# Top-32 masked attention and two expert layers: maximum of halves with a PSUM source, scores at the end of a step, lists merged in one tile

**Profiler page.** How to read it: one execution, slowest core, us unless ns; L and a number is a source line. 1 busy time by engine, 2 the same in 40 slices (tenths; PEclk the granted TensorE clock), 3 DMA queues, 4 the chain that set the end, 5 groups by cost and what they waited for, 6 DMA issues and landing times.

```text
span 896.9 us, 13790 instructions
## 1 busy us (share of the span) xinstructions
PE 837.6 (93%) x4795; PEld 703.3 (78%) x4795; DVE 530.6 (59%) x1486; ACT 372.5 (42%) x683; POOL 268.1 (30%) x241
## 2 busy tenths in 40 slices
PE   5799988987999999788999999999999999999998
PEld 4677877874666666656878999889898999899886
DVE  6999999789999999766262533332141412332111
ACT  4666767455876786435254312222030311122010
POOL 5676766338674788212111300000000000000000
PEclk9689999998998999889999999999999999999999
DMA  9520000042345324149361700201011200000001
GB/s 184 135 89 19 13 13 24 1 142 83 118 130 200 130 95 141 36 137 351 138 210 50 271 1 1 94 24 71 1 34 60 94 0 0 0 0 0 35 23 47
DMA packets 56453, 71.69 MB, mean 80 GB/s; under 512 B 33728, under 2 KB 33728, under 8 KB 56384
## 3 DMA queue, kind: packets, MB, share of 16 engines
q1 hardware_dynamic: 50928, 58.78, 19.8%
q0 software_dynamic: 3376, 11.54, 3.8%
q10 hardware_dynamic: 2080, 0.52, 0.3%
HBM read 59.30 MB, written 11.53 MB: 79 GB/s over the span
## 4 chain that ended last, share of the span: by engine, by line
PE 58%; DVE 32%; issue 5%; DMA 2%; ACT 1%; SPq 1%; POOL 1%; ACTq 0%; POOLq 0%
PE bank L1726 17%; PE bank L1728 17%; PE bank L1727 17%; DVE tops L1235 15%; DVE high_left L1239 9%; DVE pair_low L1239 3%; PE bank L1896 2%; DMA w_raw<-in_moe_w_dram 2%; PE bank L1721 2%; DVE pair_high L1225 1%; PE bank L1787 1%; DVE den L1291 1%; ACT w2h L1016 1%; PE bank L1879 1%; DVE tops L1278 1%
## 5 line engine op out<-in xcount | busy, mean ns | idle before, releaser
L1726 PE MATMUL bank<-xT,w1h 128*128 128x384 f32 x384 | 128.9, 336 | 0.6 <-issue 0.6
L1728 PE MATMUL bank<-xT,w1h 128*128 128x384 f32 x384 | 128.5, 335 | 0.0
L1727 PE MATMUL bank<-xT,w1l 128*128 128x384 f32 x384 | 128.4, 334 | 0.0
L1142 ACT ACTIVATE hT<-bank 128x384 fp32r<-128x384 f32 x96 | 46.9, 491 | 194.5 <-PE bank L1728 194.4
L1663 DVE SCALAR_TENSOR_TENSOR hT<-bank,hT 128x384 fp32r<-128x384 f32 x96 | 52.7, 557 | 126.1 <-ACT hT L1142 125.6
L1728 PE MATMUL bank<-w2l,hT 128*128 128x512 f32 x288 | 112.3, 390 | 0.0
L1727 PE MATMUL bank<-w2h,hT 128*128 128x512 f32 x288 | 112.3, 390 | 0.0
L1726 PE MATMUL bank<-w2h,hT 128*128 128x512 f32 x288 | 112.2, 390 | 0.0
L746 POOL TENSOR_TENSOR att<-ex,sc 128x576 f32<-128x576 f32 x70 | 97.9, 1414 | 12.8 <-ACT sc L920 12.3
L1787 PE MATMUL bank<-v_one,attT 128*128 128x65 f32 (+1 forms) x800 | 91.3, 272 | 3.1 <-ACT av L939 2.7
L1787 PEld LDWEIGHTS bank<-v_one,attT 128*128 128x128 f32 (+1 forms) x800 | 84.2, 186 | 12.5 <-issue 8.2
(11 more groups left out here) (300 smaller groups left out, 1605.9 us busy)
## 6 DMA issues: line engine op xcount, KB each, us to landing
w_raw<-in_moe_w_dram SPq DMA_DIRECT2D x84, 512.0 KB, 5.6
q_raw<-in_q_dram SPq DMA_DIRECT2D x18, 128.0 KB, 3.0
v_one<-in_v_dram SPq DMA_DIRECT2D x18, 128.0 KB, 3.1
out_dram<-x_tok SPq DMA_DIRECT2D x9, 256.0 KB, 2.0
w_early<-in_moe_w_dram SPq DMA_DIRECT2D x4, 512.0 KB, 8.2
y_dram<-zero POOLq DMA_DIRECT2D x2, 896.0 KB, 6.7
y_dram<-b_ys POOLq DMA_DIRECT2D x7, 256.0 KB, 4.3
k_raw<-in_k_dram SPq DMA_DIRECT2D x6, 256.0 KB, 4.4
```

What stands on the lines that cost most here:

```text
L1142: nc.scalar.activation(hTh(b)[:, f, :], bank[:, HB + f % 4, 0:BW], ACT.Relu).then_inc(h_high, 1)
L1726: nc.tensor.matmul(dst, high_lhs, high_rhs, start=start, stop=False)
L1727: nc.tensor.matmul(dst, low_lhs, high_rhs, start=False, stop=False)
L1728: return nc.tensor.matmul(dst, high_lhs, low_rhs, start=False, stop=stop)
```

**Old kernel.**

- median of 3 runs: 900.91 us (899.83 to 904.78)
- profiled execution: its time, its span: 898.66 us, 896.9 us
- busy in the whole span: TensorE 837.6 us (93%), VectorE 530.6 (59%), ScalarE 372.5 (42%), GpSimd 268.1 (30%)
- VectorE busy, 40 to 100 us: 59.76 of 60 us
- VectorE busy, 100 to 200 us: 90.21 of 100 us
- VectorE busy, 200 to 300 us: 98.85 of 100 us
- VectorE busy, 300 to 400 us: 86.99 of 100 us
- TensorE busy, 470 to 900 us: 423.12 of 430 us
- chain that ended last: TensorE 58%, VectorE 32%, issue 5%, DMA 2%
- merge of the lists (L1278), mean of 34: 182 ns

**Reference program.**

```python
scores = scale * np.matmul(q, k.transpose(0, 1, 3, 2))
kth = np.partition(scores, -32, axis=-1)[..., -32:-31]       # 32nd largest of a row of 576
scores = np.where(scores >= kth, scores, -1e9)
scores = scores - np.max(scores, axis=-1, keepdims=True)
attn = np.exp(scores)
attn = attn / (np.sum(attn, axis=-1, keepdims=True) + 1e-09)
x = matmul(attn, v)                                          # as 1152 tokens x 512
# first layer: logits = x @ w_gate + modality_bias[modality_id]; one of 8 experts per token,
#   x = gate * (relu(x @ w1[e]) @ w2[e]), hidden width 1024
# second layer: sum over 4 experts of p[:, e] * (relu(x @ w1b[e]) @ w2b[e]), p = normalised domain_probs
```

**Patch.** The maximum of halves is a scalar_tensor_tensor that reads the second half from PSUM and scales it on the way, and the first half from `sc`; TensorE's scores of an even step therefore wait for the maximum of the pair before. TensorE's scores and ScalarE's copy of them go from the beginning of a step to its end. The tile `tops` holds both lists side by side, the minima's in rising order with one very large element behind, and the merge is one minimum reduction over pairs. The denominators' addition of 1e-9 goes from VectorE to ScalarE, for all tiles but the last. Group A's ranks and the steps behind them come one step earlier, and there are fewer unread products: 5 in each of the steps 35, 36 and 37, and none in 38 and 39, where there were 8 in each of 35 to 39.

```diff
@@ -193,7 +193,7 @@
         v_one = [values[b].take(f"v_one{b}", [P, H, KC, W]) for b in range(B)]
         q_raw = keys[1].take("q_raw", [P, H, D])
         q_high = keys[1].take("q_high", [P, H, D], F32R)
-        tops = keys[1].take("tops", [P, 2, 2, 8 * 8])
+        tops = keys[1].take("tops", [P, 2, 2, 9 * 8])
         thr = keys[1].take("thr", [P, 8])
         negmax = keys[1].take("negmax", [P, 8])
 
@@ -249,11 +249,12 @@
         SB, TBK, AVB, MB, TXB = 0, 2, 3, 4, 7
         LAST, SUMS = 0, P
         BIG = 2.0 ** 80
-        TOP, MERGED, LOW = 0, 32, 48
+        SCALE = float(D) ** -0.5 * BIG
+        TOP, LOW, ABOVE, MERGED = 0, 32, 48, 49
         RING, EXR, ATR = 8, 4, 3
         EXP_LAG, TR_LAG, AV_LAG = 2, 5, 6
         STEPS = HEADS + AV_LAG
-        RANKS_AT, TOKENS_AT, A_START, A_STEP, SPREAD = 36, 39, 41, 9, 4
+        PICK_AT, PLACE_AT, RANKS_AT, TOKENS_AT, A_START, A_STEP, SPREAD = 32, 33.2, 35, 38, 40, 9, 4
         RARE = SPREAD + 1
         HB, HTB, YB, XB = 0, 2, 4, 7
 
@@ -344,6 +345,7 @@
         high_made = sem("high_made")
         both_added = sem("both_added")
         low_made = sem("low_made")
+        above_set = sem("above_set")
         top_step = sem("top_step")
         drop_made = sem("drop_made")
         thr_found = sem("thr_found")
@@ -900,7 +902,7 @@
                 if p == g and g >= RING:
                     act.wait_ge(att_made, g + 1 - RING + 1)
                 nc.scalar.activation(sc[:, g % RING:g % RING + 2, cols], bank[:, score_bank(p):score_bank(p) + 2, 0:HS],
-                                     ACT.Copy, scale=float(D) ** -0.5 * BIG).then_inc(sc_copied, 1)
+                                     ACT.Copy, scale=SCALE).then_inc(sc_copied, 1)
 
             def exponent(g):
                 k, r = g // 2, g % RING
@@ -937,6 +939,10 @@
                 if h == 0 and t >= 2:
                     act.wait_ge(x_ready, t - 1)
                 nc.scalar.activation(av[:, t % 2, h, :], bank[:, head_banks(g)[1], SUMS:SUMS + W], ACT.Copy).then_inc(av_copied, 1)
+                if h == H - 1 and t < T - 1:
+                    act.wait_ge(av_copied, g + 1)
+                    act.wait_ge(norm_step, 2 * t)
+                    nc.scalar.activation(den[:, :], av[:, t % 2, :, D], ACT.Copy, bias=1e-9).then_inc(norm_step, 1)
 
             def read_x(t):
                 act.wait_ge(turn_made, turn_use["x", t])
@@ -1045,8 +1051,6 @@
             for p in range(STEPS):
                 clock.now = p
                 high, low = q_at(p)
-                if p < HEADS:
-                    copy_scores(p)
                 if high is not None:
                     read_q(high, "qh", qTh, mixed_h)
                 if low is not None:
@@ -1069,6 +1073,8 @@
                     drop(p - 2 * EXP_LAG + 1)
                 if 0 <= p - EXP_LAG < HEADS:
                     exponent(p - EXP_LAG)
+                if p < HEADS:
+                    copy_scores(p)
                 if p % H == (3 if p < H else 1) and p // H + 1 < T:
                     round_q(p // H + 1)
                 if p == H:
@@ -1200,6 +1206,8 @@
 
             for t in range(SPLIT + 1):
                 key_low(t)
+            nc.vector.memset(tops[:, :, :, ABOVE:ABOVE + 1], -NEG).then_inc(above_set, 1)
+            dve.wait_ge(above_set, 1)
             step = chain(prn_step)
             dve.wait_ge(small_loaded, 64)
             step(nc.vector.tensor_reduce(out=pr_s[:, :], in_=pr[:, :, :], axis=AX.X, op=ALU.add))
@@ -1222,7 +1230,8 @@
                 dve.wait_ge(sc_copied, g0 + 2)
                 if k >= 1:
                     dve.wait_ge(low_made, k)
-                nc.vector.tensor_tensor(pair_high[:, :, :], sc[:, pair, 0:HS], sc[:, pair, HS:S], ALU.max).then_inc(high_made, 1)
+                nc.vector.scalar_tensor_tensor(out=pair_high[:, :, :], in0=bank[:, score_bank(g0 + 1):score_bank(g0 + 1) + 2, 0:HS], scalar=SCALE,
+                                               in1=sc[:, pair, 0:HS], op0=ALU.mult, op1=ALU.max).then_inc(high_made, 1)
 
             def find_thresholds(g0, between, work_beside):
                 k, b, steps = g0 // 2, g0 // 2 % 2, g0 // 2 * 19
@@ -1233,6 +1242,10 @@
 
                 def eight(j, at, rows, counter):
                     nc.vector.max(out=tops[:, b, j, at:at + 8], in_=rows).then_inc(counter, 1)
+                    pause()
+
+                def eight_rising(j, at, rows):
+                    nc.vector.max(out=tops[:, b, j, at + 7:at - 1:-1], in_=rows).then_inc(top_step, 1)
                     pause()
 
                 def without(j, at, rows, left):
@@ -1261,25 +1274,26 @@
                         between[i]()
                 dve.wait_ge(low_made, k + 1)
                 for j in range(2):
-                    eight(j, LOW, pair_low[:, b, j, :], top_step)
+                    eight_rising(j, LOW + 8, pair_low[:, b, j, :])
                 for j in range(2):
                     dve.wait_ge(top_step, steps + 11 + j)
-                    without(j, LOW, pair_low[:, b, j, :], pair_low[:, b, j, :])
+                    without(j, LOW + 8, pair_low[:, b, j, :], pair_low[:, b, j, :])
                 for j in range(2):
                     eight(j, TOP + 24, high_left[:, j, :], top_step)
                 if len(between) > 2:
                     between[2]()
                 for j in range(2):
                     dve.wait_ge(top_step, steps + 13 + j)
-                    eight(j, LOW + 8, pair_low[:, b, j, :], top_step)
+                    eight_rising(j, LOW, pair_low[:, b, j, :])
                 if k + 1 < HEADS // 2:
                     find_high(k + 1)
                 dve.wait_ge(top_step, steps + 18)
-                nc.vector.tensor_tensor(tops[:, b, :, MERGED:MERGED + 16], tops[:, b, :, TOP + 30:TOP + 14:-1], tops[:, b, :, LOW:LOW + 16], ALU.min).then_inc(top_step, 1)
+                nc.vector.tensor_reduce(out=tops[:, b, :, MERGED:MERGED + 17], in_=tops[:, b, :, TOP + 15:ABOVE + 1].rearrange("p j (c i) -> p j i c", c=2),
+                                        axis=AX.X, op=ALU.min).then_inc(top_step, 1)
                 dve.wait_ge(top_step, steps + 19)
                 if g0 >= RING:
                     dve.wait_ge(drop_made, g0 - RING + 2)
-                nc.vector.tensor_reduce(out=thr[:, g0 % RING:g0 % RING + 2], in_=tops[:, b, :, TOP + 31:MERGED + 16], axis=AX.X, op=ALU.max).then_inc(thr_found, 1)
+                nc.vector.tensor_reduce(out=thr[:, g0 % RING:g0 % RING + 2], in_=tops[:, b, :, MERGED:MERGED + 17], axis=AX.X, op=ALU.max).then_inc(thr_found, 1)
 
             def divide(t, heads, k, done):
 
@@ -1287,6 +1301,8 @@
                 cols = slice(heads.start * D, heads.stop * D)
 
                 def first():
+                    if t < T - 1:
+                        return
                     dve.wait_ge(av_copied, t * H + heads.stop)
                     nc.vector.tensor_scalar(den[:, heads].rearrange("p (h o) -> p h o", o=1), av[:, t % 2, heads, D:W], 1e-9, None, ALU.add).then_inc(norm_step, 1)
 
@@ -1551,9 +1567,9 @@
                                             f32(high[:, c * n:(c + 1) * n, :]), ALU.subtract).then_inc(done, 1)
 
             def beside():
-                yield from clock.until(RANKS_AT - 4)
+                yield from clock.until(PICK_AT)
                 yield from pick(GA, 0, TB, 1)
-                yield from clock.until(RANKS_AT - 2.4)
+                yield from clock.until(PLACE_AT)
                 yield from place(GA, 1, clock.until(TOKENS_AT - 2))
                 yield from clock.until(A_START + 4)
                 yield from carry()
@@ -1747,6 +1763,7 @@
                 whole, sums = head_banks(g)
                 if g == HEADS - 1:
                     pe.wait_ge(sc_copied, HEADS)
+                    pe.wait_ge(high_made, HEADS // 2)
                     pe.wait_ge(a_hT_copied, 2 * SPREAD)
                 elif g >= 1:
                     pe.wait_ge(attT_copied, g)
@@ -1768,6 +1785,8 @@
                     pe.wait_ge(turn_read, turn_use["ql", t])
                 if p >= 2:
                     pe.wait_ge(sc_copied, p)
+                    if p % 2 == 0:
+                        pe.wait_ge(high_made, p // 2)
                 pairs = [both for high, low, b in parts for both in ((high, kTh[b]), (low, kTh[b]), (high, kTl[b]))]
                 for j, (query, key) in enumerate(pairs):
                     for i in range(2):
@@ -1884,8 +1903,8 @@
 
             def dense_products(p):
 
-                if p >= RANKS_AT - 1:
-                    return 8
+                if p >= RANKS_AT:
+                    return 5
                 return 3 - 2 * (p // H == SPLIT) - ((p - AV_LAG) // H == SPLIT)
 
             def keep_dense(bk, n):
@@ -1912,14 +1931,14 @@
                 pe.wait_ge(k_split, T)
                 for p in range(H, A_START):
                     yield from clock.until(p)
-                    if p < A_START - 1:
-                        keep_dense(MB + 2, dense_products(p))
```

(8 more changed lines are left out.)

**Outcome.** The kernel now needs 0.9% more time.

The kernel after takes 911.34 us (median of 9 runs, 906.0 to 916.1), against 902.09 us for the kernel before in the same sessions (9 runs, 899.54 to 905.83). The ratio is 1.009, with a 95% interval of 1.0057 to 1.0123. It is slower, by some 9 us. The profiled execution has a span of 910.5 us.

The account below looks back on a forecast made before the run. VectorE was taken to bound the first 360 us, finding top-32 thresholds for 36 pairs of heads. The terms -11 - 6 - 5 + 2 + 3 gave -17 us, so 884 us, range 873 to 895.

Parts of the forecast that it names:

- The maximum gets shorter once one source is in PSUM: VectorE's maximum of halves, first 360 us: without stretching under GpSimd's sum, it falls from 1.14 to 0.82 us a pair.
- That is worth 11 us: VectorE's maximum of halves: 0.32 us saved in each of 36 pairs, 11 us of gain.
- Moving the scores costs 3 us of new waits: Scores behind a step's other products: the move takes nearly all of 4.7 us slack in expert-product steps, adding 3 us.
- den on ScalarE, 6 us: Eight one-element adds of 997 ns leave VectorE for ScalarE: 8 us at most, 6 counted as the reciprocal may wait.
- unread products, 5 us: Steps 35 to 39: 25 fewer products take 11 us off TensorE, of which 5 us come back.
- the merge costs 2 us: On VectorE, a reduction over 68 elements replaces an elementwise minimum: 0.06 us more a pair, 2 us.
- Everything behind attention only shifts: After the first 360 us: the matmuls behind VectorE's stretch only shift with it.
- The slower side: Scores later than the maximum wants, 1 us lost in each of 36 pairs: +14, 915 us; slower given 0.07.

**Why the prediction was wrong.**

The forecast was a gain of 17 us, 884 us in a range of 873 to 895. The median is 911.3 us.

**The main cause.** The kernel went from 902.1 to 911.3 us because the maximum of halves, once it read the second half of the scores from PSUM, held their bank, and because the scores were put at the end of a step to live with that. Either way the scores come late for the next maximum. VectorE, which had been busy 98.85 of 100 us from 200 to 300 us and waited for no copy of scores, now waited 31.3 us for them. With scores at the head of a step and the maximum from SBUF again, and all else of the change kept, the kernel took 895.7 us and that wait was 4.6 us. That is 15.6 us for this one pair of decisions; the rest of the change gave 6.7 us back.

**How the 15.6 us arise.** The late scores use up the slack between TensorE and VectorE. TensorE idled 36.0 us for the mask (31.2 before). At one such place, after 1.55 us of idling, four expert instructions took 3.20 us where they take 1.88 at full clock: the granted clock was 0.58 in that stretch, so TensorE had fallen from 2.4 to 1.2 GHz for most of it. With the scores behind those products the loss goes into VectorE's wait. Four unread products in each such idle time brought the changed kernel from 911.3 to 900.9 us and its clock from 0.944 to 0.966; in the kernel before they gave 0.6 us, and with early scores and the SBUF maximum they cost 2.1 us, both inside the noise. With the filling, late scores and held bank together cost 900.9 - 897.8 = 3.1 us. So, by the medians, the filling takes away 12.5 of the 15.6 us. The Trainium skill, page "TensorE: Matmul & The Clock Gate", section "HAM oscillation — how this bites in real kernels", describes bursts of matmuls that run at half clock after waits for DMAs between them. The trace agrees in part, with 3.20 against 1.88 us behind a wait, but this wait was for GpSimd and lasted 1.55 us, and one of 1.16 us in the kernel before was followed by the full 1.88 us pace.

**What stays open.** How much of the 12.5 us is the clock's in attention can only be bounded from single profiled executions. Up to the last maximum, the two decisions cost 13.1 us as they are (it starts at 368.87 against 355.77 us) and 4.7 us with the filling (363.12 against 358.44). Of these 8.4 us less, 5.8 are a gain of the changed kernel and 2.7 a loss of the other one. From the last maximum to the end, the changed kernel takes 541.6 us, the one with early scores and SBUF maximum 541.7, and with the filling they take 536.3 and 537.6: there the filling gives 4 to 5 us in both orders, so this part of its gain has nothing to do with late scores. Nor does the clock look harmless in the order of before: over 59 runs of the kernel before, time was some 4.6 us shorter for 0.01 more clock, which is a tie and not yet a cause. As an estimate from that slope, a fall from 0.960 to 0.944 alone would be worth 7 us.

**Point by point.**

- *The maximum gets shorter once one source is in PSUM.* Right, and more than I said: 750 ns on average instead of the 820 forecast, from 1141 on average. The Trainium skill, page "SBUF — State Buffer", section "SBUF: two separate sides", calls the pair of ports that VectorE and GpSimd share an exclusive lock, which a VectorE instruction with two SBUF inputs takes against a GpSimd instruction that reads SBUF. The runs agree: the maximum took 0.74 us alone and 1.72 us started 0.32 us behind GpSimd's sum, and all 36 of the PSUM form lay between 0.73 and 0.76 us. 24 of the 36 in the kernel before were as short as that already; one of 5.29 us, under three GpSimd instructions in a row, made up about a third of what the average had above 0.74 us.
- *That is worth 11 us.* Wrong, and this is a step that failed. The price of the PSUM source was not counted: the bank stays occupied until VectorE has read it. With the order of before, the PSUM source made the kernel 8.9 us slower than the SBUF source (904.6 against 895.7 us), since TensorE stood 26.3 us for the maximum.
- *Moving the scores costs 3 us of new waits.* Wrong, the step that decided the sign. I read 4.7 us of slack from one pair, took the move to use nearly all of it, and had no term for a slower TensorE. VectorE's new waits for copies of scores are 31.3 us. The clock is not the whole of it: with the idle time filled they are still 25.0 us, and the two decisions, which I had at 8 us of gain (11 for the shorter maximum less 3), then cost 3.1 us. At the clock that was granted they cost 15.6.
- *den on ScalarE, 6 us; unread products, 5 us; the merge costs 2 us.* Together I had 9 us of gain, and together they gave 6.7 us (902.4 to 895.7 us). Their shares were not separated. The merge itself went from 182 to 219 ns, 0.04 us a pair and not 0.06. The stretch of the unread products did shorten: the maximum of pair 19 (counted from 0) starts 8.3 us earlier in the changed kernel, though with early scores and the PSUM maximum only 1.2 us earlier (203.30 against 204.47 us), for the same fewer products.
- *Everything behind attention only shifts.* Wrong by 5.5 us between the last maximum and the first expert slot (39.5 against 34.1 us), at TensorE's lower clock (0.80 against 0.92 from 370 to 440 us): a set of ten attention products takes 2.37 us there, and 1.30 in the filled kernel, whose stretch is 35.4 us. With early scores, with either maximum, the stretch is 36.6 us, so 3 us of the 5.5 at most go with the late order. Behind the first slot it held within 1.4 us. Each of these is one profiled execution.
- *The slower side.* The way there was named correctly, scores later than the maximum wants them through the loop of threshold, mask, transposes and scores, with 1 us lost in each of 36 pairs, at 915 us, and was given 7 in 100. The runs show 31.3 us in 19 waits. The sum to 915 left out the 2 us of the merge; with them it is 917. What was missing is what would carry it there: the bank that is held, and TensorE at half clock on that loop.

**What to carry to other kernels.**

A shorter instruction on the engine that bounds a stretch is worth its time only if what feeds it stays ahead: ask how long its new operand's buffer is now occupied, and which producer then loses its head start. When work is moved toward the end of a step, work the slack out over many pairs, and once more with TensorE at half clock behind its idle times: here one pair's 4.7 us stood for all 36. A few unread products placed inside the idle time are a quick test of whether a loss goes through the clock. A gain, as here from 911.3 to 900.9 us, says that it does; no gain does not say that the clock is harmless, as the products take TensorE's time themselves.

**What the runs showed that I had not expected.**

- VectorE and GpSimd can slow each other both ways. With late scores and both halves in SBUF, one copy released both readers; GpSimd's sum grew from 1411 to 1696 ns on average and the maximum stood at 959 ns, and the kernel took 936.6 us, 25 us more than with the PSUM source. With late scores the PSUM source is worth 25 us; with scores at the head of a step it costs 8.9.
- Leaving 15 us of TensorE's expert products out of the steps from 40 on brought 3.4 us, not clear of noise; adding unread products from step 39 on brought 10.5 us.
- A higher mean clock is no gain by itself: the filling took the kernel before from 0.960 to 0.969, and its time stayed at 901.5 us. Among runs of that one kernel, though, those with the higher clock were the faster ones (898.6 against 905.5 us).
